# Attention and two MLPs on one core: output products two steps later, double raw buffers for the pieces of w_out

## The diff under test

The pieces get two raw buffers; each item of their preparation has a new place in the list (the load 2.9 groups ahead of the sums, the rest within 1.4 groups after them); the stores of high and low halves have semaphores of their own, the high half is stored as soon as it is there, and a load waits only for the low half of the piece two before. To make room, two small tiles lie over others. Outputs follow two products later (`LAG = 2`), with VectorE's and ScalarE's order adapted, `u`'s preparation moved in it, and the fourth output block of every chunk taken by GpSimd.

```diff
-PIECE_AT, PIECE_EVERY = 20.3, 3.9
+PIECE_AT, PIECE_EVERY = 16.8, 3.9
         at = PIECE_AT + PIECE_EVERY * n
-        put(at, ("LP", n))
-        put(at + 1.5, ("PP", n))
-        put(at + 2.6, ("PH", n))
-        put(at + 3.1, ("PL", n))
-        put(at + PIECE_EVERY - 0.05 - 1.0, ("PS", n))
+        put(at - 2.9, ("LP", n))
+        put(at, ("PP", n))
+        put(at + 1.2, ("PH", n))
+        put(at + 1.3, ("PL", n))
+        put(at + 1.4, ("PS", n))
...
+LAG = 2
-        table_loader = sb("table_loader", [P, 1])
+        table_loader = y_out[:, 1, 0:1]
-        upT = at("upT", [P, SD])
+        upT = probT_g[:, 0:SD]
-            piece = sb("piece", [P, NP + 1, P], F32, raw_stack)
-        piece_lo = sb("piece_lo", [P, NP + 1, P], F32R, att_stack)
+            piece = sb("piece", [P, 2, NP, P], F32, raw_stack)
+        piece_lo = sb("piece_lo", [P, 2, NP, P], F32R, att_stack)
...
             def load_piece(n):
-                if n:
-                    sp.wait_ge(piece_stored, 32 * n)
+                if n >= 2:
+                    sp.wait_ge(piece_lo_stored[n % 2], 16 * (n // 2))
...
             def store_piece(n):
+                sp.wait_ge(piece_hi_ready, n + 1)
+                sp.dma_start(w_dram[q][:, 0:NP, m, :], piece_hi[:, :, :].bitcast(F32)).then_inc(piece_hi_stored, 16)
                 sp.wait_ge(piece_split, n + 1)
-                sp.dma_start(w_dram[q][:, 0:NP, m, :], piece_hi[:, :, :].bitcast(F32)).then_inc(piece_stored, 16)
-                sp.dma_start(w_dram[q][:, NP:2 * NP, m, :], piece_lo[:, 0:NP, :].bitcast(F32)).then_inc(piece_stored, 16)
+                sp.dma_start(w_dram[q][:, NP:2 * NP, m, :], piece_lo[:, n % 2, 0:NP, :].bitcast(F32)
+                             ).then_inc(piece_lo_stored[n % 2], 16)
...
             def piece_high(n):
                 act.wait_ge(piece_sums, 4 * (n + 1))
+                if n:
+                    act.wait_ge(piece_hi_stored, 16 * n)
+                    act.wait_ge(piece_split, n)
...
+            def fourth_output(c):
+                pool.wait_ge(final, FINALS * c + 2)
+                nc.gpsimd.tensor_tensor(o_stage[:, 3], o_stage[:, 2], chain_sum[:, 2], ALU.subtract).then_inc(fourth_out, 1)
...
             for quad in range(NQT):
                 for n in range(NP):
                     product(quad, n)
...
-                    if quad:
-                        outputs(quad - 1, n)
-            for n in range(NP):
-                outputs(NQT - 1, n)
+                    late = NP * (quad - 1) + n - LAG
+                    if late >= 0:
+                        outputs(*divmod(late, NP))
+            for late in range(NP * (NQT - 1) - LAG, NP * NQT):
+                outputs(*divmod(late, NP))
...
             for quad in range(NQT):
-                if c == 0 and 1 <= q < NQ - 1:
-                    quad_high(q + 1)
...
                 copy(quad, 2)
+                if c == 0 and 1 <= q < NQ - 1:
+                    quad_high(q + 1)
                 leaky(quad, 1)
...
             for quad in range(NQT):
-                if c == 0 and 1 <= q < NQ - 1:
-                    quad_low(q + 1, slice(0, 1))
+                if quad >= 2 and late_read(quad - 2):
+                    read_chain(quad - 2, 3)
                 if quad:
                     g_low(quad - 1, 1)
                     g_low(quad - 1, 4)
-                    read_chain(quad - 1, 0)
-                if c == 0 and 1 <= q < NQ - 1:
-                    quad_low(q + 1, slice(1, 3))
...
                 g_low(quad, 0)
+                if quad:
+                    read_chain(quad - 1, 0)
...
+                if quad:
+                    read_chain(quad - 1, 1)
+                if preparing:
+                    quad_low(q + 1, slice(0, 1))
                 add(quad, 1)
+                if preparing:
+                    quad_low(q + 1, slice(1, 2))
+                if quad:
+                    read_chain(quad - 1, 2)
+                add(quad, 2)
+                g_low(quad, 5)
+                if preparing:
+                    quad_low(q + 1, slice(2, 3))
```

More of the change, by code:

```diff
@@ L394 @@
 G_ORDER = (0, 5, 1, 4, 3, 2, 6)
-FINALS = 8
+FINALS = 7
+LAG = 2
 def second_order(quad):
@@ L566, in build @@
         u_reloaded = [sem(f"u_reloaded{i}") for i in range(2)]
-        piece_loaded = sem("piece_loaded")
-        piece_stored = sem("piece_stored")
+        piece_loaded = [sem(f"piece_loaded{i}") for i in range(2)]
+        piece_hi_stored = sem("piece_hi_stored")
+        piece_lo_stored = [sem(f"piece_lo_stored{i}") for i in range(2)]
         w2_loaded = [sem(f"w2_loaded{i}") for i in range(2)]
@@ L588, in build @@
         sums_apart = sem("sums_apart")
+        fourth_out = sem("fourth_out")
         ws_loaded = [sem(f"ws_loaded{i}") for i in range(2)]
@@ L917, in load_second @@
                     sp.wait_ge(s_done, S_ALL)
-                    sp.wait_ge(piece_stored, 32 * 2 * NQ)
+                    sp.wait_ge(piece_hi_stored, 16 * 2 * NQ)
+                    for i in range(2):
+                        sp.wait_ge(piece_lo_stored[i], 16 * NQ)
                 if quad >= 2:
@@ L924, in load_piece @@
                 q, m = divmod(n, 2)
-                if n:
-                    sp.wait_ge(piece_stored, 32 * n)
-                for i, slots in enumerate((slice(0, NP + 1, NP), slice(1, NP, NP - 2))):
+                if n >= 2:
+                    sp.wait_ge(piece_lo_stored[n % 2], 16 * (n // 2))
+                for i, slots in enumerate((slice(0, 6, 5), slice(1, 7, 5))):
                     src = v_out[(2 * q + i) * P:(2 * q + i + 1) * P, :].rearrange("p (a m e) -> p m a e", a=2, m=2)
-                    sp.dma_start(piece[:, slots, :], src[:, m]).then_inc(piece_loaded, 16)
+                    sp.dma_start(piece[:, n % 2, slots, :], src[:, m]).then_inc(piece_loaded[n % 2], 16)
             def store_piece(n):
                 q, m = divmod(n, 2)
+                sp.wait_ge(piece_hi_ready, n + 1)
+                sp.dma_start(w_dram[q][:, 0:NP, m, :], piece_hi[:, :, :].bitcast(F32)).then_inc(piece_hi_stored, 16)
                 sp.wait_ge(piece_split, n + 1)
-                sp.dma_start(w_dram[q][:, 0:NP, m, :], piece_hi[:, :, :].bitcast(F32)).then_inc(piece_stored, 16)
-                sp.dma_start(w_dram[q][:, NP:2 * NP, m, :], piece_lo[:, 0:NP, :].bitcast(F32)).then_inc(piece_stored, 16)
+                sp.dma_start(w_dram[q][:, NP:2 * NP, m, :], piece_lo[:, n % 2, 0:NP, :].bitcast(F32)
+                             ).then_inc(piece_lo_stored[n % 2], 16)
             def load_quad_raw(n):
@@ L996, in store_outputs @@
                 ends = c == NCH - 1
-                for a, j, count in ((0, 0, 5), (0, 1, 6), (1, 0, 7), (1, 1, 0)) if ends else ((0, 0, 5), (0, 1, 6), (1, 1, 7), (1, 0, 8)):
+                for a, j, count in ((0, 0, 5), (0, 1, 6), (1, 0, 7), (1, 1, 0)) if ends else ((0, 0, 5), (0, 1, 6), (1, 1, 0), (1, 0, 7)):
                     if count:
@@ L1000, in store_outputs @@
                     else:
-                        sp.wait_ge(sums_apart, NCH + 1)
+                        sp.wait_ge(fourth_out, c + 1)
                     rows = out[a * KT * P:(a + 1) * KT * P, c * CH + j * HALF:c * CH + (j + 1) * HALF]
@@ L1124, in add @@
                 def add(k, to, a, b, op):
[L1125 to L1129, removed]
+                    raw = piece[:, n % 2]
+                    nc.gpsimd.tensor_tensor(raw[:, to], raw[:, a], raw[:, b], op).then_inc(piece_sums, 1)
+                pool.wait_ge(piece_loaded[n % 2], 32 * (n // 2 + 1))
+                add(0, 3, 5, 6, ALU.add)
+                add(1, 4, 0, 5, ALU.subtract)
                 pool.wait_ge(piece_sums, 4 * n + 1)
@@ L1136, in piece_low @@
                 pool.wait_ge(piece_hi_ready, n + 1)
-                nc.gpsimd.tensor_tensor(piece_lo[:, 0:NP], piece[:, 0:NP], piece_hi[:, :].bitcast(F32), ALU.subtract
+                nc.gpsimd.tensor_tensor(piece_lo[:, n % 2, 0:NP], piece[:, n % 2, 0:NP], piece_hi[:, :].bitcast(F32), ALU.subtract
                                         ).then_inc(piece_split, 1)
@@ L1188, in _ @@
                     first_difference(c - 1)
+                token_sums(quad)
+                if c and q == 0:
+                    fourth_output(c - 1)
                 if c == 0 and q + 2 < NQ:
                     quad_sums(q + 2)
-                token_sums(quad)
             first_difference(NCH - 1)
-            pool.wait_ge(final, FINALS * (NCH - 1) + 2)
-            nc.gpsimd.tensor_tensor(o_stage[:, 3], o_stage[:, 2], chain_sum[:, 2], ALU.subtract).then_inc(sums_apart, 1)
+            fourth_output(NCH - 1)
         @block.tensor
@@ L1614, in transposed @@
                     act.wait_ge(att_done, JOB["av1", u - 1] + 1)
+                    act.wait_ge(combined, COMBINED[u])
                 if part == WHOLE:
@@ L1664, in last_sums_high @@
                 if n < 2:
-                    act.wait_ge(piece_stored, 32 * 2 * NQ)
+                    act.wait_ge(piece_hi_stored, 16 * 2 * NQ)
```

(69 more changed lines are left out.)

## The computation

```python
# attention: softmax over all pairs of 4-fold downsampled q, k, v, repeated 4 times,
# plus softmax of a band |i - j| < 4 at full length. q, k, v: (4, 8, 576, 64)
x = attn_out.transpose(0, 2, 1, 3).reshape(2304, 512)
# first MLP, d_ff 768
h = np.maximum(np.maximum(x @ w1, x @ w2), x @ w3)
y = h @ w_out
# second MLP, d_ff 2048
h = y @ w_in
g = np.maximum(0.01 * h, h)
out = g @ w_out2
```

## Where the time went without the edit

| what | before |
|---|---|
| time, median of 3 runs | 820.89 us (816.63 to 824.53) |
| the profiled execution | 819.6 us, span 817.5 us |
| TensorE busy, share of span | 746.6 us, 91% |
| TensorE weight loads | 705.8 us, 86% |
| VectorE | 548.2 us, 67% |
| ScalarE | 374.7 us, 46% |
| GpSimd | 330.4 us, 40% |
| HBM | 193 GB/s over the span |

### One profiled run, no edit

How to read it: one execution, slowest core, us unless ns; L and a number is a source line. 1 busy time by engine, 2 the same in 40 slices (tenths; PEclk the granted TensorE clock), 3 DMA queues, 4 the chain that set the end, 5 groups by cost and what they waited for, 6 DMA issues and landing times. The chain is left out here.

```text
span 817.5 us, 14929 instructions
## 1 busy us (share of the span) xinstructions
PE 746.6 (91%) x5724; PEld 705.8 (86%) x5724; DVE 548.2 (67%) x848; ACT 374.7 (46%) x868; POOL 330.4 (40%) x361
## 2 busy tenths in 40 slices
PE   8999976799959995999997989898999998999995
PEld 7899976688848884999997988898999997999994
DVE  6876844576655453276665668788865778865766
ACT  4675453454433531344264445455444545444541
POOL 3984353343433463343033545326422326323324
PEclk9999987899979997999998999999999999999999
DMA  8533735555534315320367957764984764875742
GB/s 280 200 144 113 217 96 170 159 178 183 165 114 138 94 46 166 114 77 28 103 250 276 357 210 259 262 251 181 351 337 191 287 250 180 316 300 192 283 159 77
DMA packets 81909, 158.50 MB, mean 194 GB/s; under 512 B 7824, under 2 KB 68240, under 8 KB 75696
## 3 DMA queue, kind: packets, MB, share of 16 engines
q1 hardware_dynamic: 81840, 157.57, 54.6%
HBM read 118.75 MB, written 38.80 MB: 193 GB/s over the span
## 5 line engine op out<-in xcount | busy, mean ns | idle before, releaser
L1370 PE MATMUL mlp_ps<-x_hi,wa_lo 128*128 128x288 f32 (+1 forms) x288 | 102.7, 356 | 1.2 <-ACT half_max L1728 1.1
L1372 PE MATMUL mlp_ps<-x_hi,wa_hi 128*128 128x288 f32 (+1 forms) x288 | 98.5, 342 | 0.0
L1371 PE MATMUL mlp_ps<-x_lo,wa_hi 128*128 128x288 f32 (+1 forms) x288 | 98.3, 341 | 0.0
L1552 PE MATMUL att_ps<-h_last_a,wa_hi 128*128 128x384 f32 x192 | 66.6, 347 | 18.3 <-DVE h_last_b L2164 18.0
L1125 POOL TENSOR_TENSOR piece<-piece 128x128 f32<-128x128 f32 x64 | 29.3, 478 | 123.7 <-DMA piece<-in_w_out 122.5
L1554 PE MATMUL att_ps<-h_last_a,wa_hi 128*128 128x384 f32 x192 | 65.4, 340 | 0.0
L1553 PE MATMUL att_ps<-h_last_b,wa_hi 128*128 128x384 f32 x192 | 65.2, 340 | 0.0
L1370 PEld LDWEIGHTS mlp_ps<-x_hi,wa_lo 128*128 128x128 f32 x288 | 55.4, 192 | 6.8 <-ACT half_max L1728 1.3
L1372 PEld LDWEIGHTS mlp_ps<-x_hi,wa_hi 128*128 128x128 f32 x288 | 55.2, 192 | 4.5
L1371 PEld LDWEIGHTS mlp_ps<-x_lo,wa_hi 128*128 128x128 f32 x288 | 55.6, 193 | 4.0
L1370 PE MATMUL mlp_ps<-h_hi,wo_lo 128*128 128x288 f32 (+1 forms) x96 | 36.0, 375 | 24.8 <-DVE h_lo L2004 24.8
(11 more groups left out here) (244 smaller groups left out, 2386.3 us busy)
## 6 DMA issues: line engine op xcount, KB each, us to landing
wa_hi<-w_scratch SPq DMA_DIRECT2D x24, 1792.0 KB, 10.5
u_even<-u_scratch SPq DMA_DIRECT2D x8, 1792.0 KB, 7.4
u_odd<-u_scratch SPq DMA_DIRECT2D x8, 1792.0 KB, 7.0
kq_in<-in_kq_whole SPq DMA_DIRECT2D x12, 608.0 KB, 4.7
w_scratch<-piece_hi SPq DMA_DIRECT2D x16, 448.0 KB, 3.1
w_scratch<-piece_lo SPq DMA_DIRECT2D x16, 448.0 KB, 4.4
u_scratch<-u_even SPq DMA_DIRECT2D x4, 1792.0 KB, 8.3
u_scratch<-u_odd SPq DMA_DIRECT2D x4, 1792.0 KB, 8.4
```

The source lines that it names most:

```text
L1370: nc.tensor.matmul(ps, wlo, xhi, start=(n == 0), stop=False)
L1371: nc.tensor.matmul(ps, whi, xlo, start=False, stop=False)
L1372: last = nc.tensor.matmul(ps, whi, xhi, start=False, stop=(n == len(pairs) - 1))
L1552: nc.tensor.matmul(ps, wlo[:, m], ghi, start=(opens and q == 0), stop=False, skip_group_check=True)
```

## On the chip

The edit saved 7.9% of the run time.

| what | before | after |
|---|---|---|
| time, median | 819.03 us (4 runs, 816.63 to 824.53) | 755.39 us (4 runs, 752.79 to 756.17) |
| the profiled execution | 819.6 us, span 817.5 us | 755.77 us, span 753.5 us |
| TensorE busy, share of span | 746.6 us, 91% | 730.5 us, 97% |

The ratio is 0.9209, with a 95% interval of 0.9153 to 0.9264: 64 us less, where 41 us were forecast, and outside the range of 766 to 798 us.

What follows compares the result with a forecast made beforehand. TensorE was taken to bound the kernel (746.6 of 817.5 us busy), so only its idle and low-clock time could be gained: 820.9 - 28 - 4 - 9 = 780 us, range 766 to 798 us.

Steps and rivals of the forecast that it cites:

- the pieces' round: First phase, w_out's pieces: store, next load, sums and ScalarE's rounding follow in turn; TensorE restarts after 9.3 us idle.
- 28 us of idle time: First phase: of 36.3 us of TensorE waits around w_out's pieces, two raw buffers and earlier loads save about 28 us.
- 4 us of clock: First phase: low-clock stretches around those waits, granted 0.7 to 0.8 in three slices from 100 to 160 us, shrink by about 4 us.
- 9 us in the second phase: Second phase: TensorE waits 12.6 us for low halves of g, in eight waits of at most 2.2 us; 9 us saved.
- two products of slack: Second phase: two further products, about 2 us of TensorE work, stand between a low half of g and its use.
- The way to a slower kernel: Earlier pieces meet fuller engines, later chain reads hold TensorE: 24 quads at 2 us, 830 us; over 1% slower: chance 0.03.

## Looking back

### Why the prediction was too cautious: the first phase gave 40 us for 32, the second 24 for 9

The kernel went from 819.0 to 755.4 us; 780 us was forecast, in a range of 766 to 798.

**Main cause of the outcome.** It has two parts that add up. About 40 us come from the first phase, where the preparation of w_out's pieces no longer makes ScalarE stand in its order (its wait for the pieces' sums: 72.1 us before, 2.9 us after); with this part alone the kernel took 780.1 us. About 24 us come from the second phase, where the outputs' lag and the order of VectorE's work together take nearly all waits from TensorE (22.5 us idle before, 5.3 after); with this part alone it took 797.0 us.

**That the pieces' round holds TensorE in the first phase: right.** The forecast took it from one round in which the store, the next load, the sums, ScalarE's rounding and TensorE's restart follow each other. With two buffers at the old places the first phase shrank from 424.4 to 389.9 us, so this dependency is shown to be the cause. Not foreseen was that the new places give about 21 us even with the wait of one buffer kept. The likely reason is that more work then lies between the load and the first in-order engine that needs it; that run keeps the earlier store of the high half as well, and the two were not tried apart.

**28 us of idle time and 4 us of clock in the first phase: 30.5 and 9.4.** The idle term was right within 10%. The clock term was mis-sized: it was guessed from three slices of the page between 100 and 160 us, without a row, and left out two more that grant 0.7, at 225 and 306 us. What it costs is seen in the busy time for the same instructions, 382.7 us at a mean grant of 0.94 and 373.3 us at 0.99. The trace bears that out: in the first phase TensorE was busy for 29.5 us in six stretches granted about half of the clock (1.2 GHz) before, 5.4 us of them at 230 to 240 us and 5.2 at 315 to 325, and for 10.0 us in two after. Half of the difference, an estimate for work at half rate, is 9.7 us. The Trainium skill, in "TensorE: Matmul & The Clock Gate", section "The HAM clock gate", says that an idle TensorE is put on half of its 2.4 GHz, 1.2 GHz, until it has been busy again. The trace of before agrees: no instruction ran from 435.8 to 441.2 us, and up to 445.0 the grant was 0.53, while behind an idle time of 2.1 us at 480.7 it stayed at 1.00. A wait need not be that long: in the kernel with the changed orders and no lag the longest wait of this phase was 2.5 us, up to 527.1 us, and from 528.0 to 538.2 us the grant was 0.50. TensorE alone, kernel before:

```profile
481.00:486.00 5.00, 5.00 (x31) 1.00 1.00 373
441.20:445.00 3.80, 3.79 (x12) 0.53 0.07 27
435.80:441.20 5.40, 0.00 (x0) 0.70 1.00 425
```

The 3.8 us in the middle hold 12 matmuls, and 5.0 us at the full clock hold 31: such waits were paid twice.

**9 us in the second phase: 24.0. This is the step that failed:** the term was mis-sized, and the lag was credited with what only the lag and the new orders give together.

Its size was read from the wrong stretch. The waits were taken from 455 us on and gave 12.6 us. The phase begins at 424.4 us, and its longest wait, 5.4 us, lies at 441. The page's own row for this line had 18.0 us, as TensorE's waits over the whole span show (us in total, times, longest):

```profile
PE att_ps L1552 <- DVE h_last_b L2164: 18.0, 9, 5.4
```

With the rows left out for being small (1.9, 1.2 and 1.0 us) it is 22.1 us, and of that all but 5 us went, not the part that was allowed for.

Its mechanism was that two products of slack, about 2 us, give the low halves of g time. Two runs show that this is half of it. With the lag but the old orders the low halves held TensorE for only 0.2 us, and yet the kernel took 942.5 us, as VectorE stood 156 us at chain reads and kept the sums behind them from TensorE. With the changed orders but no lag (and the pieces' part in) the low halves were down to 1.5 us as well, since chain reads and the preparation of u no longer stand ahead of them on VectorE; in their place came 32.1 us of waits for the chain reads in two rows, and the kernel took 816.4 us against 780.1 us with the pieces' part alone. Whether these new waits hide part of the old ones is not shown. So the lag alone costs 121 us and the orders alone cost 36 us, while the two together gain 23 to 25 us: the low halves go first, the reads go later, and the outputs wait the two products that make the later reads early enough.

The longest wait shows the old order at work. Kernel before, timeline: GpSimd's sums of u wait for a load, ScalarE rounds them when they come, VectorE stands 4.65 us for that rounding with the low halves of g behind it, and TensorE 5.43 us for those:

```profile
433.87 0.74 POOL L1092 TENSOR_TENSOR u_sums<-u_raw 128x256 f32<-128x256 f32 x1 [9.53 <-DMA u_raw<-in_w_in]
...
436.91 1.06 ACT L1764 ACTIVATE u_even<-u_sums 128x1024 fp32r<-128x1024 f32 x1 [2.62 <-POOL u_sums L1097]
...
438.00 1.79 DVE L2105 TENSOR_TENSOR u_even<-u_sums,u_even 128x1024 fp32r<-128x1024 f32 x1 [4.65 <-ACT u_even L1764]
...
439.71 1.35 DVE L2164 TENSOR_TENSOR h_last_b<-wa_plain,h_last_a 128x384 fp32r<-128x384 f32 x1
...
441.20 0.66 PE L1552 MATMUL att_ps<-h_last_a,wa_hi 128*128 128x384 f32 x1 [5.43 <-DVE h_last_b L2164]
```

**The way to a slower kernel.** It named later chain reads that hold TensorE at every quad. They do not with the lag; without it they are just what was measured (32.1 us of waits). The other half of it, fuller engines in the stretch where the pieces now start, was not measured by itself: TensorE's longest wait there is one of 3.0 us for a low half of h, at 75 us, and with the two buffers in, the earlier places still gained 6 us.

**Open.** How much of the second phase's gain is due to moving u's preparation and how much to moving the chain reads was not tried apart. Of the 6.7 us of busy time that the second phase lost the low clock behind the 5.4 us wait explains about 2 (3.8 us at half rate); the rest was not traced to a cause.

### What to carry to other kernels

Before you size a change to an engine's order, draw the whole chain of in-order engines that a late transfer passes through; the wait that is listed on the busiest engine is its last link. A second buffer at the first link gave 34 of 40 us here, an earlier load with the old wait about 21. A consumer's delay and the producers' order are one change: try them as a pair, as each half alone may lose more than the pair gains (here the delay alone took 942 us and the pair 797, from 820 us; the orders alone took 816 us and the pair 755, from 780 us). Cut phases at their first and last instruction, not at round times, and add to the idle time what the low clock behind the waits costs.

### What the runs showed of the hardware

TensorE's clock fell behind an idle time of 5.4 us to 0.53 of full speed for 3.8 us and stayed full behind one of 2.1 us; in another kernel of this case it was at 0.50 behind one of 2.5 us. TensorE's busy time for the same 5724 matmuls fell by 16 us (746.6 against 730.5). In stretches granted about half of the clock it was busy for 33.3 us before and 10.0 us after, which makes about 12 of the 16 us (an estimate for work at half rate); the rest was not traced to a cause. The DMA side took the faster kernel with one new wait of TensorE, 0.4 us for a load of u: in the second phase it moved 266 GB/s instead of 250, and the median time to landing of the weights it reads there was 9.2 us, against 10.5 before.
